# Order of the carried-state and masked-score matmuls in the outputs of a chunked retention kernel

**Trace summary.** How to read it: one execution, slowest core, us unless ns; L and a number is a source line. 1 busy time by engine, 2 the same in 40 slices (tenths; PEclk the granted TensorE clock), 3 DMA queues, 4 the chain that set the end, 5 groups by cost and what they waited for, 6 DMA issues and landing times.

```text
span 496.3 us, 7055 instructions
## 1 busy us (share of the span) xinstructions
PE 478.4 (96%) x2576; PEld 409.6 (83%) x2576; DVE 208.6 (42%) x379; ACT 170.5 (34%) x301; POOL 100.6 (20%) x87
## 2 busy tenths in 40 slices
PE   4888998999999999999999999999999999999997
PEld 4777777888888888888888888888888879999997
DVE  3978787532223823322222631222221874630640
ACT  1434345433234623423233422323231641222212
POOL 1434332222222211232222210222222050000000
PEclk9999999999999999999999999999999999999999
DMA  8987780520000000000000003200002000011003
GB/s 294 396 277 247 242 306 2 230 108 0 0 0 1 0 0 1 1 0 0 0 0 2 0 1 114 109 0 0 0 0 81 5 0 1 1 63 65 1 1 127
DMA packets 8146, 33.23 MB, mean 67 GB/s; under 512 B 832, under 2 KB 2496, under 8 KB 5824
## 3 DMA queue, kind: packets, MB, share of 16 engines
q1 hardware_dynamic: 8128, 32.98, 18.1%
HBM read 29.84 MB, written 3.15 MB: 66 GB/s over the span
## 4 chain that ended last, share of the span: by engine, by line
PE 86%; DVE 8%; issue 3%; DMA 1%; ACT 1%; SPq 0%; POOLq 0%; DVEq 0%; POOL 0%
PE bank L1024 10%; PE bank L940 9%; PE bank L939 9%; PE bank L941 9%; PE bank L929 9%; PE bank L930 9%; PE bank L931 9%; PE bank L1039 7%; PE bank L953 2%; PE bank L958 2%; PE bank L954 2%; DVE st L588 2%; PE bank L983 1%; PE bank L985 1%; PE bank L984 1%
## 5 line engine op out<-in xcount | busy, mean ns | idle before, releaser
L338 POOL TENSOR_TENSOR w2l<-w2raw,w2h 128x512 fp32r<-128x512 f32 x48 | 63.7, 1327 | 215.1 <-ACT w2h L437 215.1
L673 DVE SCALAR_TENSOR_TENSOR hl<-bank,hh 128x512 fp32r<-128x512 f32 x48 | 33.2, 691 | 167.7 <-ACT hh L443 167.7
L929 PE MATMUL bank<-uth,w1h 128*128 128x512 f32 x192 | 75.0, 391 | 0.7 <-DVE utl L663 0.7
L931 PE MATMUL bank<-uth,w1l 128*128 128x512 f32 x192 | 74.7, 389 | 0.0
L930 PE MATMUL bank<-utl,w1h 128*128 128x512 f32 x192 | 74.7, 389 | 0.0
L939 PE MATMUL bank<-hh,w2h 128*128 128x512 f32 x192 | 74.7, 389 | 0.0
L940 PE MATMUL bank<-hl,w2h 128*128 128x512 f32 x192 | 74.7, 389 | 0.0
L941 PE MATMUL bank<-hh,w2l 128*128 128x512 f32 x192 | 74.7, 389 | 0.0
L443 ACT ACTIVATE hh<-bank 128x512 fp32r<-128x512 f32 x48 | 28.7, 598 | 88.3 <-PE bank L931 88.3
L437 ACT ACTIVATE w2h<-w2raw 128x512 fp32r (+1 forms) x48 | 30.2, 630 | 67.0 <-PE bank L941 67.0
L929 PEld LDWEIGHTS bank<-uth,w1h 128*128 128x128 f32 x192 | 36.0, 188 | 8.5 <-DVE utl L663 1.1
(11 more groups left out here) (86 smaller groups left out, 695.2 us busy)
## 6 DMA issues: line engine op xcount, KB each, us to landing
att<-attn SPq DMA_DIRECT2D x7, 1152.0 KB, 6.9
w1raw<-w SPq DMA_DIRECT2D x4, 1024.0 KB, 6.8
w2raw<-w SPq DMA_DIRECT2D x4, 1024.0 KB, 7.8
att<-attn SPq DMA_DIRECT2D x10, 384.0 KB, 4.8
out_T<-stage SPq DMA_DIRECT2D x7, 384.0 KB, 2.3
tab<-decay SPq DMA_DIRECT2D x8, 258.0 KB, 3.3
winraw<-w_in SPq DMA_DIRECT2D x1, 2048.0 KB, 11.4
wsp_raw<-w_sp SPq DMA_DIRECT2D x1, 1920.0 KB, 7.4
```

Of the source, the lines that this page charges most:

```text
L338: nc.gpsimd.tensor_tensor(w2l[k][:, :], w2raw[:, f, :], raw(w2h[k])[:, :], ALU.subtract).then_inc(w2_lo, 1)
L673: nc.vector.scalar_tensor_tensor(out=hl[k][:, :], in0=hid_ps[k][:, :], scalar=0.0, in1=raw(hh[k])[:, :], op0=ALU.max, op1=ALU.subtract).th ...
L929: mm(hid_ps[k][:, :], w1h[k][:, s], uth[t % 2][:, c, :], start=(c == 0), stop=False)
L931: m = mm(hid_ps[k][:, :], w1l[k][:, s], uth[t % 2][:, c, :], start=False, stop=(c == CT - 1))
```

**Old kernel.**

| what | value |
|---|---|
| time, median of 3 runs | 498.08 us |
| profiled execution, its own time and its span | 498.13 us, 496.3 us |
| TensorE busy | 478.4 us (96% of the span) |
| TensorE granted clock | 1.0 in every stretch |
| L856 matmul records (carried state), one of them | 80, 272/275/377 ns min/median/max |
| L862 matmul records (masked scores), one of them | 192, 272/273/323 ns |
| TensorE waits at L883 for VectorE (L607), 0 to 110 us | 5.3 us in 7 waits |
| TensorE waits at L856 for VectorE (L588), 0 to 110 us | 0.3 us in 1 wait |

**Reference program.**

```python
# retention, for B=2, H=8, S=768, D=64
state = np.zeros((B, H, D, D))
for t in range(S):
    state = gamma * state + outer(k[:, :, t], v[:, :, t])     # gamma per head
    y[:, :, t] = scale * (q[:, :, t] @ state)
x = y, heads side by side                                      # (B, S, 512)
# first block: low-rank mixing over tokens, then an MLP
h = (x.transpose(0, 2, 1) @ U) @ V                             # rank 32
u = x + h.transpose(0, 2, 1)
x = u + np.maximum(u @ w_ch1, 0) @ w_ch2                       # 512 -> 2048 -> 512
# second block: spatial gating
h = np.maximum(x @ w_in, 0); u, v = h[..., :512], h[..., 512:]
v = layer_norm(v)
out = (u * (w_spatial @ v + b_spatial)) @ w_out
```

**Change tried.** All waits of `outputs` now stand at its start, the masks' included. The two parts are interleaved by chunk: the carried-state matmul of a chunk, then the two masked-score matmuls of the same chunk, then the next chunk. The number of matmuls, their shapes and their operands are the same. Each region of the bank is now opened by its own `start=True`.

```diff
             def outputs(i, g, k):
 
+                pe.wait_ge(masked_a, 2 * i + g + 1)
+                pe.wait_ge(masked_b, 2 * i + g + 1)
                 if g == 0:
                     pe.wait_ge(q_decayed, i + 1)
                 pe.wait_ge(state_done, (NC - 1) * i + (G - 1 if g == 0 else NC - 1))
                 if not (isinstance(i, int) and i == 0):
                     pe.wait_ge(xt_done, 2 * i + g - 1)
-
-                def part(c):
-                    return slice((c - g * G) * P, (c - g * G + 1) * P)
-
-                first = max(g * G, 1)
-                for c in range(first, (g + 1) * G):
-                    mm(y_ps[g][:, part(c)], st[k][:, c - 1, :], qd[k][:, c - 1, :], start=(c == first), stop=False,
-                       skip_group_check=True)
-                pe.wait_ge(masked_a, 2 * i + g + 1)
-                pe.wait_ge(masked_b, 2 * i + g + 1)
-                for c in range(g * G, (g + 1) * G):
+                for j in range(G):
+                    c = g * G + j
+                    o = slice(j * P, (j + 1) * P)
+                    if c:
+                        mm(y_ps[g][:, o], st[k][:, c - 1, :], qd[k][:, c - 1, :], start=True, stop=False,
+                           skip_group_check=True)
                     for a in range(2):
-                        m = mm(y_ps[g][a * DH:(a + 1) * DH, part(c)],
-                               att[k][:, 3, c * P + a * DH:c * P + (a + 1) * DH],
-                               am[g][:, a, part(c)], start=False, stop=True, skip_group_check=True)
+                        m = mm(y_ps[g][a * DH:(a + 1) * DH, o], att[k][:, 3, c * P + a * DH:c * P + (a + 1) * DH],
+                               am[g][:, a, o], start=(c == 0), stop=True, skip_group_check=True)
                 m.then_inc(y_done, 1)
```

**After the run.** The edit cost 1.2% of the run time.

The changed kernel took 502.58 us (median of 5 runs, 501.42 to 506.09) against 498.0 us before (497.91 to 498.13). Over all its 32 timed executions the ratio to before is 1.0119, with a 95% interval of 1.0078 to 1.0161; that is 498.0 x 1.0119 = 503.9 us, 5.9 us slower. The 32 executions fall into two sets: 22 short ones from 501.42 to 503.14 us, mean 502.60, and 10 long ones from 506.00 to 507.73 us, mean 506.95. The two sets make the 5.9 us: 4.6 us in every execution, and 4.35 us more in 10 of 32, which is 1.36 on average. The profile after is of a short execution (span 500.5 us, before 496.3); a long one is shown further down.

What follows compares the result with a forecast made beforehand. One TensorE-VectorE loop through group 1's outputs was taken to bound the retention rounds. Group 1's 0.5 us growth over seven rounds gave 3.5 us, perhaps 0.1 more in the first: 501.4 us, range 499.2 to 503.6.

Steps and rivals of the forecast that it cites:

- a switch back to a wide matmul: Group 1 outputs on TensorE: from the last 64-wide record to the next wide matmul takes 0.81 - 0.61 = 0.20 us.
- The loop and the groups: Retention rounds: group 1's outputs lie on the bounding loop; group 0 grows about 0.45 us inside a 0.75 us VectorE wait.
- The mask waits moved ahead: Start of outputs: earlier mask waits cost nothing; group 1's masks end at 39.57 and 40.13 us, its outputs start at 41.47.
- The size of a switch: Group 1 outputs: each chunk pays both switches, 0.69 us; three take 2.06 against 1.57 before, so 0.5 us more.
- one visible gap for each switch: Group 1 outputs: 0.10 us extra going from 128 to 64 wide, 0.20 us from last 64-wide record to next wide matmul.
- The sum over the rounds: Retention rounds: group 1's growth in seven rounds gives 3.5 us, perhaps 0.1 more in the first; VectorE hides the last.
- the masked-score matmuls wait for the sum into a region just written: Experiment's rival for group 1: accumulating into the region just written causes the wait; avoiding it gives 498.0 to 499.0 us.
- the prediction's way to 497.4 us: Outputs: weight loads hide the switches; moving the mask wait saves up to 0.10 us in seven rounds; chance of faster 0.07.
- the 0.10 us between the wide and the 64-wide matmuls: Outputs: 0.10 us once where the engine goes from 128 to 64 wide; the rival gave it to the old mask wait.
- a switch of one spacing of 0.11 us: Group 1 outputs: if a switch costs only one record spacing, the growth is 0.22 x 7 = 1.5 us.
- The one near 5 us: Masked-score blocks: if four lone 64-wide records don't overlap as well, the growth is nearer 5 us.

**Why the prediction missed: right loop, switch undersized, the clock at the start left out.**

The forecast was 501.4 us, with a range of 499.2 to 503.6, against 498.0 before. By the ratio of all executions the changed kernel took 503.9 us. The 22 short ones of its 32 executions took 502.6 us, and the 10 long ones 506.95. Two terms of the sum failed: a switch back to a wide matmul was put at too little, and a longer slow start of TensorE was not in the sum at all.

**Main cause.** TensorE pays for each change between 128-wide and 64-wide matmuls, and the change turns one pair of switches in a group into three. On the group that lies on the loop that sets the length of a round (group 1, chunks 3 to 5), this costs 0.69 us a round, 4.6 us in every execution; the long executions add the rest of the 5.9 us. The group took 1.57, 1.91 and 2.26 us with one, two and three pairs of switches. With only that group interleaved the kernel took 502.73 us; with both groups put back in the old order, the waits and start flags left as in the change, it took 498.16.

**The loop and the groups: right.** The prediction put the outputs of group 1 on the path, and those of group 0 inside a wait of 0.75 us for VectorE. With only group 0 interleaved a steady round took 8.87 us against 8.86, and in the changed kernel the wait, counted from where the next matmul could have started, had shrunk from 0.82 to 0.13 us. Group 0 grew by 0.69 us, not by the 0.45 of the prediction, and only just fitted.

**The mask waits moved ahead: right.** They were called free, since the masks end over a microsecond before TensorE gets there. The kernel with the waits ahead and the old order had a ratio of 0.9991 (0.9975 to 1.0008).

**The size of a switch: the term that failed.** Every chunk of group 1 was put at 0.69 us, from the spacing of the records and one visible gap for each switch. The first chunk took that, the second and the third 0.79: 0.37 us for the 64-wide block, as forecast, and 0.42 for a wide matmul behind such a block where 0.32 was forecast. Twice the missing 0.10 us is the 0.20 that the group was forecast too short. The missing time is within the fp32 matmul. Its two records start 0.22 us apart behind 64-wide matmuls and 0.12 behind wide ones. The weight loads fit this: behind a wide matmul they run 0.11 us ahead, behind a 64-wide one the load starts only with its own matmul, after 0.17 us of idle time, which the carried-state matmuls had 32 times after the change and never before. That the late load is the reason is argued, not shown; no run moves the loads alone. The profile before had the 0.10 us already: the projection up took 0.62 us behind a 64-wide block and 0.51 behind the MLP's wide matmuls, and in the first round six records of the carried-state line took 0.94 us behind such a block and a wait of 0.31 us, against 0.83 in the steady rounds. The growth of a group was so put at 0.5 us instead of 0.69, and the sum at 3.5 us; the spans differ by 4.2 us and the times of the short executions by 4.6.

The Trainium skill, "TensorE: Matmul & The Clock Gate", section "The mechanism" of Part 3, says that a weight load is pulled ahead of running matmuls when the row groups don't conflict or when it goes to the background weight buffer. The trace agrees for loads behind a matmul of the same width, which start 0.11 us ahead of their own matmul while the one before still runs. Where the width changes none is pulled ahead: load and matmul start within 0.01 us of each other.

**The sum over the rounds: right in kind for the last six, by luck for the first two.** The prediction counted seven rounds of group 1's growth, with 0.1 us more in the first, and hid the last one behind VectorE's work. The trace has the first scores of round 7 late by 4.16 us and the end of the span by 4.2, so the last round is hidden. Rounds 2 to 6 add 0.67 to 0.70 each. The first two went otherwise than forecast: round 0 grew by 1.26 us, since nothing hides group 0 there (twice 0.69, less a wait of 0.31 us for VectorE that it used up, and about 0.2 us more that this doesn't account for), and round 1 shrank by 0.29, since it used up a 0.86 us wait of its projection up for VectorE. Together that is 0.97 us, near the 1.1 that the prediction had for the two, because the two errors nearly cancel. The table of lateness shows 0.73 of it, as the traced execution happened to begin its state products 0.24 us earlier.

**The rivals.** That the masked-score matmuls wait for the sum into a region just written falls: with as many switches and no two matmuls in a row on one region the kernel took 502.52 us. That the switches would turn out hidden, the prediction's way to 497.4 us, falls with the same numbers; and the 0.10 us between the wide and the 64-wide matmuls stayed when the mask wait between them was gone (0.77 us against 0.76), so it wasn't the wait's. Of the two other sizes in the prediction, a switch of one spacing of 0.11 us would have given 1.5 us and falls. The one near 5 us came close to the 4.6 of the short executions by chance: it let four lone 64-wide records overlap less well, and they took the 0.37 us of the forecast.

**What was left out: the clock at the start.** In 14 of the 38 timed executions of the changed kernel the time was 505.6 to 507.7 us. The traced one of them, at 507.30 us, ran its first matmuls at the pace of the lower clock level (1.2 GHz) until about 23.8 us; the other traced one did so until about 12, and so did the kernel before. The longer slow start made the span 5.0 us longer, 4.93 of it before round 2. In the average the long executions weigh 1.36 us, and they carry the time out of the range: without them it is 502.6. The 39 timed executions of the kernel before never went over 501.35 us. With only group 1 interleaved, in two orders, none of 8 went over 502.9 us, with only group 0 none of 10 over 500.9, with the old order and the new waits none of 10 over 498.5, but with group 0 interleaved and two pairs of switches in group 1 three of 8 took 503.4 to 505.0. So long executions were seen only where both groups change more often between widths. That this is the condition isn't shown: the kernels without them all ran on one chip, on which the changed kernel as it is was not timed beside them, and the three at 503.4 to 505.0 were not traced.

Why the slow start lasts longer is not settled. In the traced one TensorE was busy for all of the 10 us between 10 and 20 us, and transfers moved as much as in the short execution (408 and 414 GB/s against 412 and 414). Its first state products had started 0.48 us later (8.67 against 8.19 us), but that alone isn't it: in the kernel with two pairs of switches in group 1 they started later still, at 8.80 us, and by 13.0 us it ran at the higher pace. Nothing was tried that shifts the start alone.

The Trainium skill, "TensorE: Matmul & The Clock Gate", section "What's actually happening", says that the number of slow matmuls at the start differs between runs of one kernel. The two traces agree: the rise is at about 12 us in one and 23.8 in the other.

**What to carry to other kernels.**

Group matmuls by the part of the array that they use, and count the changes between 128-wide and 64-wide ones on the path: here each pair of changes cost 0.345 us a round, more than a whole wide fp32 matmul (0.22 us). A reordering of the same matmuls is not free where TensorE's own pace bounds the loop, but nearly is where a wait lies behind it, as group 0 shows in the steady rounds: its 0.69 us went into a wait of 0.82. Where a change touches the first microseconds of TensorE's work, look at several executions before taking one as the time.

**What the runs showed that was not expected.**

- Behind a 64-wide block the two records of a wide fp32 matmul start 0.22 us apart instead of 0.12, and the first load starts only with its own matmul.
- The granted clock in the profile read 1.00 from 10 to 25 us, while eight records of L839 took 1.87 us there and 0.99 us in another execution of the same kernel. At the start the lengths of equal records tell the pace, not the printed clock.
- The slow start lasted until 12 us in one execution and until 24 us in another of the same kernel; the longer one made the span 5.0 us longer.
